# VectorE's three gates of a stage set among its other SBUF steps, in a fused mix, gated and rational two-layer kernel

### What is the reference?

```python
def _attn_ref(x, weight_gen):                   # x (2, 4096, 192), weight_gen (2, 4096, 8, 7)
    w = softmax(weight_gen, axis=-1)            # 1e-9 added to the sum
    x_unf = x_pad[:, idx, :].reshape(B, S, K, H, group)       # 7 earlier tokens of each token
    return np.einsum('bshk,bskhg->bshg', w, x_unf).reshape(B, S, D)

def _moe_ref(x, w_gate, w_val, w_out):          # 8192 tokens, 192 -> 1536 -> 192
    gate = 1.0 / (1.0 + np.exp(-(x @ w_gate)))
    return (gate * (x @ w_val)) @ w_out

def _moe2_ref(x, w_in, w_out, a, b):            # 192 -> 2048 -> 192
    h = x @ w_in
    h2 = h * h
    P = a[0] + a[1] * h + a[2] * h2 + a[3] * h2 * h
    Q = 1.0 + np.abs(b[0]) * np.abs(h) + np.abs(b[1]) * h2
    return (P / (Q + 1e-06)) @ w_out
```

### What was edited?

Only the order of VectorE's instructions changes; their number and operands are the same. In the loop over the stages from 5 to 68 the order was: gate `m`; Newton product, reciprocal and quotient of pair `p - 3` (with the low parts of y or x before the quotient in one stage of four each); gates `m + 1` (then the turn of y) and `m + 2`; the softmax or turning steps of x; the numerators; Newton product, reciprocal and quotient of pair `p - 2`. Now that last quotient is made in the next stage, behind gate `m`, and the gates `m + 1` and `m + 2` stand among the steps of pair `p - 3`, whose quotient is behind all three.

```diff
             for k in range(OFF2, TAIL_AT):
                 m, p = 3 * k, 2 * (k - OFF2)
                 gated(m)
-                newton_product(p - 3)
+                quotient(p - 4)
+                if k % 4 == 1:
+                    if k // 4 - 1 in TURNED:
+                        y_low(k // 4 - 1)
+                    gated(m + 1)
+                    newton_product(p - 3)
+                else:
+                    newton_product(p - 3)
+                    gated(m + 1)
+                if k % 4 == 0:
+                    y_turn(k // 4 - 1)
                 reciprocal(p - 3)
-                if k % 4 == 1 and k // 4 - 1 in TURNED:
-                    y_low(k // 4 - 1)
+                gated(m + 2)
                 if k % 4 == 3 and k // 4 + 1 in TURNED:
                     x_low(k // 4 + 1)
                 quotient(p - 3)
-                gated(m + 1)
-                if k % 4 == 0:
-                    y_turn(k // 4 - 1)
-                gated(m + 2)
                 if k % 4 == 0 and k // 4 - 1 not in TURNED:
                     y_low(k // 4 - 1)
                 if k % 4 == 1:
...
                 numerators(p + 1)
                 newton_product(p - 2)
                 reciprocal(p - 2)
-                quotient(p - 2)
+            quotient(2 * (TAIL_AT - OFF2) - 4)
             for k in range(TAIL_AT, NK):
```

### Where does the old version spend its time?

How to read it: one execution, slowest core, us unless ns; L and a number is a source line. 1 busy time by engine, 2 the same in 40 slices (tenths; PEclk the granted TensorE clock), 3 DMA queues, 4 the chain that set the end, 5 groups by cost and what they waited for, 6 DMA issues and landing times.

```text
span 1497.8 us, 31609 instructions
## 1 busy us (share of the span) xinstructions
PE 1350.9 (90%) x13368; PEld 1189.4 (79%) x13368; DVE 1124.6 (75%) x1396; ACT 1104.5 (74%) x1445; POOL 626.9 (42%) x341
## 2 busy tenths in 40 slices
PE   6899899999999999999999999999999999988877
PEld 5688787887887878888888888888888888877765
DVE  7667778777778767777877877877776876676686
ACT  4378787877777876777867777787777786677765
POOL 0545453544544363463445445354454434222221
PEclk9999999999999999999999999999999999999989
DMA  8100202111021110102011021201101011000000
GB/s 222 38 31 16 61 15 66 26 36 37 19 66 26 52 40 11 56 26 66 26 52 40 1 66 26 66 26 41 33 16 63 26 47 36 1 12 25 12 8 17
DMA packets 46926, 58.00 MB, mean 39 GB/s; under 512 B 4928, under 2 KB 35010, under 8 KB 46784
## 3 DMA queue, kind: packets, MB, share of 16 engines
q1 hardware_dynamic: 46576, 55.75, 12.7%
q10 hardware_dynamic: 144, 0.23, 0.1%
q0 software_dynamic: 64, 0.00, 0.0%
HBM read 37.87 MB, written 16.52 MB: 36 GB/s over the span
## 4 chain that ended last, share of the span: by engine, by line
DVE 33%; ACT 26%; PE 23%; issue 17%; ACTq 0%; POOL 0%; POOLq 0%; DVEq 0%
DVE work L1089 10%; ACT work L747 9%; ACT work L755 8%; DVE work L1096 7%; PE acc L536 7%; ACT work L754 7%; PE ring L461 6%; DVE u L1066 5%; PE ring L466 5%; PE ring L478 4%; DVE work L1075 3%; DVE work L1071 3%; DVE work L1105 2%; DVE xt L1026 1%; ACT work L769 1%
## 5 line engine op out<-in xcount | busy, mean ns | idle before, releaser
L1227 POOL TENSOR_TENSOR work<-work 128x1024 f32<-128x1024 f32 (+1 forms) x136 | 306.8, 2256 | 329.5 <-ACT work L755 329.4
L536 PE MATMUL acc<-out_w,work 64*128 64x192 f32 x4096 | 409.1, 327 | 9.1 <-DVE work L1105 6.1
L1071 DVE TENSOR_TENSOR work<-ring,work 128x512 f32<-128x512 f32 (+1 forms) x272 | 179.5, 660 | 295.8 <-ACT work L747 295.8
L536 PEld LDWEIGHTS acc<-out_w,work 64*128 64x128 f32 x4096 | 354.5, 188 | 33.8 <-PE acc L536 8.6
L754 ACT ACTIVATE work<-ring,coef 128x512 f32<-128x512 f32 (+1 forms) x272 | 186.7, 686 | 245.3 <-PE ring L482 211.9
L536 PE MATMUL acc<-out_w,u 64*128 64x192 f32 x3072 | 317.8, 331 | 1.2
L909 POOL TENSOR_TENSOR mixed<-mixed,prod 128x768 f32<-128x768 f32 (+1 forms) x90 | 160.2, 1780 | 345.8 <-DVE work L1105 342.1
L536 PEld LDWEIGHTS acc<-out_w,u 64*128 64x128 f32 x3072 | 275.7, 194 | 22.2 <-PE acc L536 5.1
L461 PE MATMUL ring<-yt,in_w 64*128 64x512 f32 (+1 forms) x408 | 132.2, 434 | 101.8 <-DVE u L1066 93.7
L747 ACT ACTIVATE work<-ring,coef 128x512 f32<-128x512 f32 (+1 forms) x272 | 214.8, 790 | 0.0
L1075 DVE SCALAR_TENSOR_TENSOR work<-work,coef,ring 128x512 f32<-128x512 f32 (+1 forms) x272 | 194.9, 716 | 9.5
(11 more groups left out here) (102 smaller groups left out, 2862.5 us busy)
## 6 DMA issues: line engine op xcount, KB each, us to landing
window<-in_x_dram SPq DMA_DIRECT2D x14, 960.0 KB, 5.3
out_dram<-zsb SPq DMA_DIRECT2D x15, 384.0 KB, 2.5
x_turned<-blocks SPq DMA_DIRECT2D x52, 96.0 KB, 2.0
y_turned<-y_stage SPq DMA_DIRECT2D x52, 96.0 KB, 1.9
xt<-x_turned SPq DMA_DIRECT2D x13, 256.0 KB, 2.9
xt<-x_turned SPq DMA_DIRECT2D x26, 128.0 KB, 3.0
yt<-y_turned SPq DMA_DIRECT2D x13, 256.0 KB, 2.9
yt<-y_turned SPq DMA_DIRECT2D x26, 128.0 KB, 3.0
```

The costliest lines, as they stand in the source:

```text
L536: last = nc.tensor.matmul(dst, src[rows, b * P:(b + 1) * P], w[rows, i, :], start=i == 0 and half == 0 and n == 0, stop=i == last_i and ha ...
L1071: nc.vector.tensor_tensor(num(n), bank("2", n // 2, n % 2), num(n), ALU.mult).then_inc(s_t2, 1)
L1227: nc.gpsimd.tensor_tensor(den(2 * p, 2), den(2 * p, 2), sqr(2 * p, 2), ALU.add).then_inc(s_q, 1)
```

### How long did it take before?

| | |
|---|---|
| time, median of 3 runs | 1498.42 us (1498.38 to 1501.44) |
| the profiled execution | 1499.59 us, span 1497.8 us, granted TensorE clock 0.962 |
| TensorE busy (matmuls) | 1350.9 us, 90% |
| VectorE busy | 1124.6 us, 75% |
| ScalarE busy | 1104.5 us, 74% |
| GpSimd busy | 626.9 us, 42% |
| chain that ended last | DVE 33%, ACT 26%, PE 23%, issue 17% |

### What was expected?

TensorE's wait for each stage's second gate was taken to bound the kernel: 106.5 us of waits plus some 52 us of clock, at most 158 us, less about 28 us coming back, gives 1368 us, 8 times in 10 between 1344 and 1402.

### What happened to the run time?

New time over old: 0.9668, so faster.

The changed kernel takes 1449.94 us (median of 4 runs, 1446.74 to 1451.66) against 1498.88 us before: a ratio of 0.9668, 95% interval 0.9647 to 0.9689. It is 49 us faster; 130 us were forecast, and the time lies above the range given.

What follows compares the result with a forecast made beforehand.

Steps and rivals of the forecast that it cites:

- what comes back by GpSimd's later start: Main loop: GpSimd mixes 1.2 to 2.7 us later and VectorE is fuller, costing 0.45 us per stage, about 28 us.
- TensorE's one standing wait: Second layer's next product waits for the ring bank that the stage's second VectorE gate frees: 106.5 us, all removed.
- the 52 us forecast: TensorE's clock in 32 long stages rises from 0.93 to 1.00, saving 1.6 us each, some 52 us.
- 158 at most: Largest possible gain in the main loop: the 106.5 us of gate waits plus some 52 us of clock.
- the floor of 1340 us: Kernel time if the whole 158 us were saved and nothing came back.
- a way to 1520 us: Rival: VectorE stands at gates for sigmoids, late quotient holds GpSimd and root; stages grow 0.35 us; chance of slower 0.04.
- the late x: Rival named only after the measurement: ScalarE's wait for the transfer of x, 28.2 us; no chance given.

### Why was the prediction wrong?

It said 1368 us, between 1344 and 1402; the kernel took 1449.94. Its direction was right, and in the main its account of the old kernel too; one term of its sum, what comes back by GpSimd's later start, was mis-sized fourfold.

**What bound the kernel before: right.** The prediction said that TensorE's one standing wait was for the second gate of a stage (106.5 us in 64 waits), which stood behind a Newton product, a reciprocal and a quotient on VectorE, and that TensorE ran on at a low clock behind the longer of those waits. Of the 106.5 us, 93.7 stood before units of the second layer; the other 12.8 were waits of the first layer's units. After the change the 93.7 are 26.0, the 12.8 are 39.8, and the granted clock rose from 0.962 to 0.991. A clock of 0.962 over 1497.8 us lacks 56.9 us of full speed, one of 0.991 over 1445.0 us lacks 13.0: the 43.9 us between them stand against the 52 us forecast. The same 13368 weight loads took 1189.4 us and then 1146.7, 42.7 us less. (Part of this lies within TensorE's idle time, so it is not added to the waits: by the profile, busy time fell by 22.1 us and idle time by 30.7, together the 52.8 us of the span.) The low clock went nearly whole. What it was worth in time is less sure: TensorE's busy time fell by 22.1 us only, though by 47.2 us, to 1303.7, in the run with halved mixing, at the same mean clock of 0.991. Of the waits for gates, 40.7 of 106.5 us went (67.7 where they were meant to, 27.0 new ones elsewhere), and 11 came back as waits for numerators.

**What the new order is worth by itself: about right.** With GpSimd's mixing steps halved the changed kernel took 1365.95 us, and the old order with the same halving 1495.02 us, 3.5 us under the kernel before. So with that lighter load the moved gates save 129 us, where the prediction had 158 at most and 130 with the full load. The changed kernel shows it itself: four stages last some 86.0 us in the middle and 78.4 us near the end, where GpSimd's mixing steps are of half size; those last four took 86.3 us before.

**What comes back: the step that failed.** The prediction gave 28 us for GpSimd's later start and VectorE's fuller stages, 0.45 us a stage. It had GpSimd start 1.2 to 2.7 us later, laid its busy time of 11.5 us end to end with the old lengths of the other steps and got 20.2 us a stage. By the floor of 1340 us that it used itself, the term measured 110 us. Of the four kinds of stage, three hang on GpSimd's loop and last 21.3, 21.7 and 24.0 us. The start came 2.5 to 5.1 us later: the moved quotient and the two gates in front of it are 2.4 us by themselves, the turn of y adds 1.0 us in one stage, and in another the gates stand 2.7 us for their sigmoids. And the prediction missed where GpSimd's sums would fall. Before, they ran mostly beside the numerators, which read PSUM and take 0.69 and 0.75 us in both kernels. Later by the moved quotient, in a shorter stage, they ran on beside the Newton product and the reciprocal, which read two tiles in SBUF. There the two engines took turns: 2.88 and 3.30 us for steps that take 1.22 us undisturbed, and 5.70 us for two sums of 2.37. Over the run VectorE was busy for 95 us more and GpSimd for 32 us more, with the same instructions.

The Trainium skill states this ("SBUF — State Buffer", section "Who interferes with whom"): a VectorE instruction with two SBUF inputs contends with a GpSimd instruction that reads SBUF, not with one that only writes it, and the ports that the two share are an exclusive lock. The runs agree: beside memsets in place of the sums, the Newton product took 1.22 us and the reciprocal 1.23.

**The main cause of the missing 82 us** is therefore GpSimd's load, shown by the halved mixing, which removed 84 us and left the old order almost as it was. One run divides it, two more bear on it. With sums that only write, as late and nearly as long as before, 41 us went: that is the exclusion, with perhaps some us for a length of 2.27 in place of 2.4 us. Lateness is in the rest: the reciprocal root, with the next sigmoid and gate behind it, still waited 30.5 us for GpSimd in that run (71.6 in the changed kernel, 6.5 before). That lateness is all of it is not shown, for the mixing steps still held up VectorE's softmax steps. Putting the quotient ahead of the third gate, so that GpSimd starts up to 2.2 us earlier, took 21 us off the changed kernel (1428.78 us), by less waiting and less exclusion together. Starting GpSimd 5.3 to 8.7 us earlier, behind the quotient of the pair before, took the root's waits down to 7.1 us and yet cost 10 us (1460.33), while the mixing then lay on VectorE's steps of the same kind. How the 43 us that are left split between the root, the softmax steps, the numerators and the turn of x was not settled.

**The rivals.** The prediction named a way to 1520 us: VectorE stands at the gates for sigmoids while the late quotient holds GpSimd and so the reciprocal root. Much of that mechanism came true: VectorE's waits for sigmoids went from 32.6 to 85.8 us and the root's for GpSimd from 6.5 to 71.6. It took part of the gain and not all of it. That the standing by itself was the loss is refuted: with halved mixing VectorE stood 98.7 us for sigmoids, in the fastest run of all. That the late x was a main part is not borne out: with its high parts made later the kernel took 1452.68 us, though there one stage gained 2.6 us and the next lost 3.6; and with sums that only write, the stage behind that wait took 20.3 us in place of 24.0.

**The range**, from 1344 to 1402 us, was too narrow because 28 us was treated as small beside 158, though it stood for the very engine that the change delays.

### What carries over to other kernels?

When a step moves on one engine, follow whoever waits for it and ask which instructions that one will now run beside. Write the loop down with starts and not only with lengths, and put in what the moved step will itself wait for; here start, mixing, sums and the rest of the reciprocal gave 21.4 us for a stage of 21.31. Steps that exclude each other, as GpSimd's sums and VectorE's reciprocals do here, take their time one after the other in such a sum. A mean over stages hides much: of the four kinds of stage here, two gained 1.8 and 1.9 us and two gained nothing. A quick test of whether an engine off the critical path sets the time is to halve its work, in the kernel before and in the kernel after; a stretch in which it has less, such as the end of the loop, may answer without a run, if the same stretch of the kernel before is set beside it.

### What was not expected of the hardware?

- A one-input instruction on VectorE was held up too: the `tensor_scalar` of 32 columns in the softmax (L938) has a median of 0.41 us before and 1.62 us after. In the kernel after it ran from 739.68 to 741.30 beside a mixing step of 739.43 to 741.26, until that one's end.
- Numerators of 512 columns, with one operand in PSUM, took 0.68 to 0.75 us in both kernels, whatever GpSimd did.
- A full clock went with waits of up to 1.7 us in these stages; in the kernel before, waits of 2.22 and 2.24 us were each followed by some 3.5 us at 0.53 or 0.54, which lies near the lower of the clock's two levels, 1.2 GHz. In the run with x's high parts later the waits for gates were as long as 3.4 us, and its mean clock was 0.973, against 0.991, at about the same total of waits (53.5 and 65.8 us).
